# Attention, soft and hard mixture of experts in one kernel: the weight parts' places in the load queue, and half of the r and k rows issued from ScalarE's queue

## The chip, the cores and the metric

The kernel runs on one core of a Trainium2 chip. The metric is device time in microseconds, the median over the runs. All data is float32.

## What is computed

The reference is three stages, the output of each feeding the next (cut to what matters):

```python
# r, k, v: [4 batches, 8 heads, 768 steps, 48]; w, u: [8, 48]
for t in range(S):
    y[:, :, t] = rt @ (state + (u * kt) outer vt)
    state = w * state + kt outer vt
x = y as [3072 tokens, 384]
# soft mixture, 8 experts x 4 slots
logits = x @ phi; d = softmax(logits, over tokens); c = softmax(logits, over slots)
slot_out[e] = relu((d.T @ x)[e] @ w1[e]) @ w2[e]          # w1, w2: [8, 384, 1024], [8, 1024, 384]
x = c @ slot_out
# hard mixture: tokens with x @ w_skip > 0 go to their argmax expert
out = x + gate * relu(x @ w1b[e]) @ w2b[e]
```

## The kernel before, in words

The program is written by hand, engine by engine: each engine has its own list of instructions, and semaphores order them. There is no scheduler; the order in the code is the order on the engine.

The attention stage treats the 768 steps of each batch as 6 chunks of 128, so there are 24 units of work, n = 4c + b (chunk c, batch b). For a unit, GpSimd makes the decayed keys `kt` (L528) and `ks` (L520), VectorE makes the decayed r `rt` (L601), the masked scores `at` (L627) and the products `rk` (L630), and TensorE runs the scores (L1012), what comes from the state (L1032), the scores times v (L1068), the keys times values (L1080), the layout changes (L1091, L1099) and every fourth unit the logits (L1109). ScalarE takes results out of PSUM: `xt` (L845), `dt` (L852), `yt` (L838). The engines work on neighbouring units at the same time: in VectorE's step m stand `rt` of unit m + 1, then `at` and `rk` of unit m; ScalarE's step m has `yt` of unit m - 1.

All loads of this stage after the first units are issued from SyncE's queue, in one loop over n = 4 to 23. For each n it waits until unit n - 4 has freed its buffer (the last of the three waits is `rk` of unit n - 4), and then issues the r and k rows of unit n (`load_raw`: four transfers of 48 rows, k and r of the even heads, k and r of the odd heads, L373 and L374), k by token (`load_nat`, L388, up to n = 19), one part of the soft mixture's first weights (`load_first`, L396 and L399) and v by token (`load_v`, L381). The buffers `raw` hold four units. Both readers of a unit's raw rows wait for all four transfers: `raw_in` at 64 per use.

The soft mixture works on two groups of four experts. The first group's weights, `w1_first` and `w2_first`, come in 16 parts of 768 KB, and TensorE waits for all 16 at once ahead of `first_layer(0)` (L1201). The second group's come later, 1.5 MB each, into buffers that the attention has left: `w1_of[7]`, `[6]`, `[5]` and `[4]` (L429, L437, L441, L444) before `first_layer(1)`.

Of the kernel before, what the change touches and what calls it, by code (L numbers as in the profile page):

```python
# [31 lines left out]
def build(nc, rT, kT, r_nat, k_nat, v_nat, w_col, u_row, phi, w1a, w2a, w_skip, w_gate, w1b, w2b, out):  # L32
    P = 128
    NCHUNK, B, HALVES, D, PAIRS, C = rT.shape
    H = HALVES * PAIRS
    DM = H * D
    KD = DM // P
    TILES = B * NCHUNK
    E, _, F = w1a.shape
    FT = F // P  # L40
    WQ = 4
# [5 lines left out]
    GE = 4  # L47
# [5 lines left out]
    HALF = P // 2  # L53
    NF = 512
    NRAW, NV, NN = 4, 4, 4
    UW = P // PAIRS
    KVN = (NCHUNK - 1) * B
    HB = 4
    AHEAD = HB - 1
    assert C == P and B == GE == REP == P // SLOTS and HALVES == 2  # L60


# [3 lines left out]
    def sb(name, shape, dt=F32):  # L66
        n = 4
        for s in shape[1:]:
            n *= s
        t = nc.alloc_sbuf_tensor_at(name, shape, dt, offset=spot[0])  # L70
        spot[0] += (n + 31) // 32 * 32
        return t
# [45 lines left out]
    r_raw = [raw[:, (b + 1) % NRAW, 0] for b in range(NRAW)]  # L118
    k_raw = [raw[:, (b + 1) % NRAW, 1] for b in range(NRAW)]
# [31 lines left out]
    part = sb("part", [P, KD, P])  # L151
# [68 lines left out]
    with ExitStack() as ctx:  # L220
        def sem(name):
            return ctx.enter_context(nc.semaphore(name))
# [9 lines left out]
        raw_in = [sem(f"raw_in{i}") for i in range(NRAW)]  # L232
        nat_in = [sem(f"nat_in{i}") for i in range(NN)]
        v_in = [sem(f"v_in{i}") for i in range(NV)]
        kt_ready, ks_ready, rt_ready, rk_ready = sem("kt_ready"), sem("ks_ready"), sem("rt_ready"), sem("rk_ready")
# [63 lines left out]
        def back(c, b, k):  # L299

            n = c * B + b - k
            return (*divmod(n, B), n) if n >= 0 else None

        def chunks(eng, step):

            for c in range(NCHUNK):
                for b in range(B):
                    step(c, b)
# [47 lines left out]
        def _(sp):  # L356
# [8 lines left out]
            def load_raw(n):  # L365

                c, i = divmod(n, NRAW)
                sp.wait_ge(rt_ready, n - NRAW + 1)
                sp.wait_ge(kt_ready, n - NRAW + 1)
                sp.wait_ge(rk_ready, n - NRAW + 1)  # L370
                for h in range(HALVES):
                    rows = slice(HALF * h, HALF * h + D)
                    sp.dma_start(k_raw[i][rows], kT[c, i, h]).then_inc(raw_in[i], 16)  # L373
                    sp.dma_start(r_raw[i][rows], rT[c, i, h]).then_inc(raw_in[i], 16)  # L374

            def load_v(n):

                c, b = divmod(n, NV)
                sp.wait_ge(kv_done, n - NV + 1)
                sp.wait_ge(dv_ready, n - NV + 1)  # L380
                sp.dma_start(vn[b][:, 0:DM], v_nat[c, b]).then_inc(v_in[b], 16)  # L381

            def load_nat(n):

                c, b = divmod(n, NN)
                if n >= NN:
                    sp.wait_ge(ks_ready, n - NN + 1)
                sp.dma_start(kn[b][:], k_nat[c, b]).then_inc(nat_in[b], 16)  # L388

            def load_first(n):  # L390

                e, part_of = divmod(n, 4)
                half = part_of % 2
                if part_of < 2:
                    cols = slice(half * KD * F // 2, (half + 1) * KD * F // 2)
                    sp.dma_start(w1_first[:, e].rearrange("p k f -> p (k f)")[:, cols], w1v[e][:, cols]).then_inc(pre_in, 16)  # L396
                else:
                    cols = slice(half * FH * DM, (half + 1) * FH * DM)
                    sp.dma_start(w2_first[:, e].rearrange("p t d -> p (t d)")[:, cols], w2v[e][:, cols]).then_inc(pre_in, 16)  # L399

            end = NCHUNK * B
# [11 lines left out]
            load_nat(3)  # L413
            sp.dma_start(phi_sb[:], phi.rearrange("(k p) s -> p k s", p=P)).then_inc(phi_in, 16)

            taken = 0
            for n in range(NRAW, end):
                load_raw(n)
                if n < KVN:
                    load_nat(n)  # L420
                if taken < 4 * GE and n % 6 != 1:
                    load_first(taken)
                    taken += 1
                if n > NV:
                    load_v(n - 1)
            load_v(end - 1)
            assert taken == 4 * GE, taken
            sp.wait_ge(kv_done, KVN)
            sp.dma_start(w1_of[GE + 3].rearrange("p k f -> p (k f)"), w1v[GE + 3]).then_inc(w1_in[3], 16)  # L429
            sp.dma_start(wr[:, :, 0:E], w_gate.rearrange("(k p) e -> p k e", p=P)).then_inc(wr_in, 16)  # L430
# [395 lines left out]
        def _(act):  # L826
# [6 lines left out]
            def take_y(c, b, n, late):  # L833

                act.wait_ge(y_done, n + 1)
                if late:
                    act.wait_ge(xn_done, n - 1)
                act.activation(yt[b % 2][:].rearrange("p o a c -> p o (a c)"), y_banks, ACT.Copy).then_inc(yt_ready, 1)  # L838

            def take_xt(c, b, n, late, at=XT):  # L840

                act.wait_ge(xt_done, n + 1)
                if late:
                    act.wait_ge(lt_done, c + 1)
                act.activation(xt[b][:].rearrange("p k c -> p (k c)"), bank[at][:, 0:KD * C], ACT.Copy).then_inc(xt_ready, 1)  # L845

            def take_dt(c, b, n):

                act.wait_ge(dt_done, n + 1)
                if n >= 1:  # L850
                    act.wait_ge(dn_done, n)
                act.activation(dt[:], dt_ps, ACT.Copy).then_inc(dt_ready, 1)  # L852

            def take_lt(c):
                act.wait_ge(lt_done, c + 2)
                act.activation(lt[:, c, :], bank[LT][:, 0:P], ACT.Copy).then_inc(lt_ready, 1)

            def step(c, b):
                looped = c > 0
                if three := back(c, b, 3):  # L860
                    take_xt(*three, looped)
                if one := back(c, b, 1):
                    take_dt(*one)
                if looped and b == 3:
                    take_lt(c - 1)
                if one := back(c, b, 1):
                    take_y(*one, looped or b >= 3)

            chunks(act, step)
            last = NCHUNK - 1  # L870
            end = NCHUNK * B
# [7 lines left out]
            for k in range(2):  # L879
                half = slice(k * HC * B, (k + 1) * HC * B)  # L880
# [68 lines left out]
            def high_of_h(f, ng):  # L949
# [3 lines left out]
                if f >= HB:  # L953
                    act.wait_ge(l2_done, ng * (FT - 1) + (f - HB + 1 + AHEAD))
                elif f < HB - 1:
                    act.wait_ge(l2_done, ng * (FT - 1) + (f - HB + 2 + AHEAD))
                else:
# [17 lines left out]
        def _(pe):  # L975
# [305 lines left out]

            pe.sem_inc(l2_done, AHEAD)
            pe.sem_inc(y2_done, GT)
# [85 lines left out]
```

## Time and profile before

| | us |
|---|---|
| median of 3 runs | 331.45 |
| lowest, highest run | 331.3, 332.68 |
| the profiled execution | 330.71 |
| its span, first to last instruction | 329.0 |
| attention, soft mixture's preparation | 0 to about 154 |
| soft and hard mixture | about 154 to 329 |

The profiled execution is 0.74 us below the median. Its span is 1.7 us shorter than its own time. TensorE is busy for 93% of the span.

### The profile page before, as it was taken

The page shows a single profiled execution, that of the slowest core. Times are in us where ns is not written, and L with a number is a line of the kernel's source. Part 1 is how long each engine was busy: PE and PEld are TensorE (multiplying, and loading weights), DVE is VectorE, ACT ScalarE, POOL GpSimd, SP SyncE. Part 2 cuts the span into 40 slices and gives each one's busy share as a digit, 9 for nine tenths or more (in the row PEclk, how much of TensorE's full clock was granted, in tenths as well). Part 3 has the DMA queues.
Part 4 walks back from the last instruction along what each step waited for, and adds up shares of the span by engine and source line. Part 5 has one row for each costly group of instructions (what it writes and reads, how often), then busy time and mean ns, then how long its engine had stood idle before and what let it go on. Part 6 is the DMA issues. An engine that isn't in the chain of part 4 may idle for free.

```text
span 329.0 us, 8737 instructions
## 1 busy us (share of the span) xinstructions
PE 305.1 (93%) x3240; PEld 252.6 (77%) x3241; DVE 184.5 (56%) x442; ACT 82.8 (25%) x171; POOL 56.6 (17%) x54
## 2 busy tenths in 40 slices
PE   7699989899978999979999977999999999999995
PEld 7488867787766877655355746699999999999994
DVE  4789878878767687574123581452525252433533
ACT  1023312221211222321111461433122222222220
POOL 2675442544443421000000000000000000000000
PEclk9879999999999899999999965999999999999999
DMA  6999999999998838755930039910202011020202
GB/s 175 265 278 308 263 258 275 286 270 287 303 271 220 256 93 286 283 228 201 428 142 2 1 117 386 402 55 2 96 0 96 0 44 52 0 96 0 96 0 96
DMA packets 26367, 56.87 MB, mean 173 GB/s; under 512 B 4832, under 2 KB 17632, under 8 KB 25312
## 3 DMA queue, kind: packets, MB, share of 16 engines
q1 hardware_dynamic: 25440, 55.13, 54.7%
q10 hardware_dynamic: 896, 1.31, 1.5%
q8 instruction: 22, 0.36, 0.5%
q14 instruction: 9, 0.07, 0.1%
HBM read 46.99 MB, written 9.44 MB: 172 GB/s over the span
## 4 chain that ended last, share of the span: by engine, by line
PE 84%; DVE 7%; issue 4%; DMA 2%; SPq 1%; ACT 1%; DVEq 0%; ACTq 0%
PE ps L1326 10%; PE ps L1324 10%; PE ps L1325 10%; PE ps L1012 8%; PE ps L1068 8%; PE ps L1091 4%; PE ps L1032 4%; PE ps L1099 3%; PE ps L1307 3%; PE ps L1220 3%; PE ps L1201 3%; PE ps L1080 3%; PE ps L1044 3%; PE ps L987 3%; DMA raw<-rT 2%
## 5 line engine op out<-in xcount | busy, mean ns | idle before, releaser
L803 DVE SCALAR_TENSOR_TENSOR h_lo<-ps,h_hi 128x512 fp32r<-128x512 f32 x48 | 32.6, 690 | 64.3 <-ACT h_hi L959 64.3
L1326 PE MATMUL ps<-w_hi,h_lo 128*128 128x384 f32 x192 | 64.7, 337 | 0.0
L1325 PE MATMUL ps<-w_lo,h_hi 128*128 128x384 f32 x192 | 64.7, 337 | 0.0
L1324 PE MATMUL ps<-w_hi,h_hi 128*128 128x384 f32 x192 | 64.6, 336 | 0.0
L959 ACT ACTIVATE h_hi<-ps 128x512 fp32r<-128x512 f32 x48 | 28.1, 598 | 79.9 <-PE ps L1307 75.0
L528 POOL TENSOR_TENSOR kt<-raw,dec_k 128x512 f32<-128x512 f32 x24 | 34.2, 1426 | 59.8 <-DMA raw<-rT 41.4
L1325 PEld LDWEIGHTS ps<-w_lo,h_hi 128*128 128x128 f32 x192 | 36.0, 188 | 1.5
L1324 PEld LDWEIGHTS ps<-w_hi,h_hi 128*128 128x128 f32 x192 | 36.0, 188 | 1.0 <-issue 0.2
L1326 PEld LDWEIGHTS ps<-w_hi,h_lo 128*128 128x128 f32 x192 | 36.1, 188 | 0.0
L1012 PE MATMUL ps<-rt,kt 48*128 48x128 f32 x384 | 30.2, 296 | 3.9 <-issue 2.7
L1012 PEld LDWEIGHTS ps<-rt,kt 48*128 48x128 f32 x384 | 25.2, 196 | 8.4 <-issue 7.3
L627 DVE TENSOR_TENSOR at<-ps,mask 128x1024 f32<-128x1024 f32 x24 | 29.2, 1218 | 4.2 <-PE ps L1012 4.2
L845 ACT ACTIVATE xt<-ps 128x384 f32<-128x384 f32 x24 | 11.8, 491 | 74.0 <-PE ps L1099 54.3
L1068 PE MATMUL ps<-at,vn 128*64 128x128 f32 x384 | 28.0, 290 | 0.4 <-issue 0.4
L1068 PEld LDWEIGHTS ps<-at,vn 128*64 128x64 f32 x384 | 21.8, 143 | 5.8 <-issue 5.0
L520 POOL TENSOR_TENSOR ks<-kn,dec_n 128x384 f32<-128x384 f32 x20 | 21.6, 1080 | 7.1 <-PE ps L1080 5.2
L987 PE MATMUL ps<-ident 128*128 128x128 f32 x102 | 17.8, 346 | 2.6 <-POOL mask L503 1.8
L592 DVE TENSOR_TENSOR x<-x,ps 128x192 f32<-128x192 f32 x24 | 8.5, 355 | 20.4 <-PE ps L1091 20.3
L601 DVE TENSOR_TENSOR rt<-raw,dec_r 128x512 f32<-128x512 f32 x24 | 18.3, 765 | 2.9 <-DMA raw<-rT 1.8
L630 DVE TENSOR_TENSOR rk<-raw 128x512 f32<-128x512 f32 x24 | 18.8, 783 | 1.3 <-PE ps L1044 1.3
L987 PEld LDWEIGHTS ps<-ident 128*128 128x128 f32 x102 | 16.8, 256 | 3.0 <-POOL mask L503 1.5
L838 ACT ACTIVATE yt<-ps 128x512 f32<-128x512 f32 x24 | 14.3, 598 | 17.8 <-PE ps L1068 17.8
(175 smaller groups left out, 377.2 us busy)
## 6 DMA issues: line engine op xcount, KB each, us to landing
w_first<-w1a SPq DMA_DIRECT2D x8, 768.0 KB, 9.3
w_first<-w2a SPq DMA_DIRECT2D x8, 768.0 KB, 9.8
a_slot<-w1a SPq DMA_DIRECT2D x4, 1536.0 KB, 6.8
x_slot<-w2a SPq DMA_DIRECT2D x3, 1536.0 KB, 10.8
out<-x SPq DMA_DIRECT2D x1, 4608.0 KB, 18.6
out<-x SPq DMA_DIRECT2D x24, 192.0 KB, 1.9
kn<-k_nat SPq DMA_DIRECT2D x20, 192.0 KB, 7.4
raw<-kT SPq DMA_DIRECT2D x40, 96.0 KB, 5.8
```

Of the source, the lines that this page charges most:

```text
L520: pool.tensor_tensor(ks[b % 2][:, :, 0:D], x_heads(kn[b][:]), dec_n[:, :, 0:D], ALU.mult).then_inc(ks_ready, 1)
L528: pool.tensor_tensor(kt[b % 2][:], k_raw[b], dec_k[:], ALU.mult).then_inc(kt_ready, 1)
L627: dve.tensor_tensor(at[i][:], scores.rearrange("p (h c) -> p h c", c=C), bcast(mask[:], 1, H), ALU.mult).then_inc(at_ready, 1)
L630: dve.tensor_tensor(rk[:], r_raw[b], k_raw[b], ALU.mult).then_inc(rk_ready, 1)
L803: dve.scalar_tensor_tensor(out=h_lo[f % HB][:], in0=bank[4 + f % HB], scalar=0.0, in1=h_hi[f % HB][:].bitcast(F32), op0=ALU.max, op1=ALU.s ...
L959: act.activation(h_hi[f % HB][:], bank[4 + f % HB], ACT.Relu).then_inc(hhi_ready, 1)
L987: pe.matmul(bank[on][:, 0:P], ident[:], ident[:], start=True, stop=True)
L1012: last = pe.matmul(scores[:, (h * PAIRS + q) * C:(h * PAIRS + q + 1) * C], kt[i][rows, q, :], rt[i][rows, q, :], start=True, stop=True, sk ...
L1068: last = pe.matmul(y_of(q, h), vn[b][:, v0:v0 + HALF], at[i][:, h * PAIRS + q, :], start=(q < 2 and not with_state), stop=True, skip_group ...
L1324: pe.matmul(bank[t][:, 0:DM], hh, w2_hi[:, f, :], start=(f == 0), stop=False)
L1325: pe.matmul(bank[t][:, 0:DM], hh, w2_lo[:, f, :], start=False, stop=False)
L1326: last = pe.matmul(bank[t][:, 0:DM], hl, w2_hi[:, f, :], start=False, stop=(f == FT - 1))
```

## The change

It does two things to the loads of the attention stage.

The 16 weight parts are given other places. Before, one went with each n from 4 on, except where n mod 6 is 1, in the order w1, w1, w2, w2 of expert 0, then expert 1, and so on: n = 4, 5, 6, 8 to 12, 14 to 18, 20, 21, 22. Now the eight w1 parts go with the even n from 6 to 20, three w2 parts with n = 21, 22, 23, and the last five w2 parts one behind the other after the loop, behind the last `load_v`.

And the k and r rows of the odd heads are issued from ScalarE's queue, behind `yt` in ScalarE's step n - 3; SyncE keeps those of the even heads.

```diff
             def load_raw(n):
                 sp.wait_ge(rk_ready, n - NRAW + 1)
-                for h in range(HALVES):
-                    rows = slice(HALF * h, HALF * h + D)
-                    sp.dma_start(k_raw[i][rows], kT[c, i, h]).then_inc(raw_in[i], 16)
-                    sp.dma_start(r_raw[i][rows], rT[c, i, h]).then_inc(raw_in[i], 16)
+                sp.dma_start(k_raw[i][0:D], kT[c, i, 0]).then_inc(raw_in[i], 16)
+                sp.dma_start(r_raw[i][0:D], rT[c, i, 0]).then_inc(raw_in[i], 16)
...
-            taken = 0
             for n in range(NRAW, end):
                 load_raw(n)
                 if n < KVN:
                     load_nat(n)
-                if taken < 4 * GE and n % 6 != 1:
-                    load_first(taken)
-                    taken += 1
+                if n >= 6 and n % 2 == 0 and n < 6 + 4 * GE:
+                    load_first(1, *divmod(n // 2 - 3, 2))
+                elif n > KVN:
+                    load_first(2, *divmod(n - KVN - 1, 2))
                 if n > NV:
                     load_v(n - 1)
             load_v(end - 1)
-            assert taken == 4 * GE, taken
+            for n in range(end - KVN - 1, 2 * GE):
+                load_first(2, *divmod(n, 2))
...
                 if one := back(c, b, 1):
                     take_y(*one, looped or b >= 3)
+                if NRAW <= c * B + b + AHEAD_RAW < NCHUNK * B:
+                    load_second_half(c * B + b + AHEAD_RAW)
+
+            def load_second_half(n):
+
+                c, i = divmod(n, NRAW)
+                rows = slice(HALF, HALF + D)
+                act.wait_ge(rt_ready, n - NRAW + 1)
+                act.wait_ge(kt_ready, n - NRAW + 1)
+                act.wait_ge(rk_ready, n - NRAW + 1)
+                act.dma_start(k_raw[i][rows], kT[c, i, 1]).then_inc(raw_in[i], 16)
+                act.dma_start(r_raw[i][rows], rT[c, i, 1]).then_inc(raw_in[i], 16)
```

SyncE's queue in the middle of the stage, units 14 and 15, before (`kn` and `vn` are the buffers of k and v by token, `w_first` is `w1_first` or `w2_first`):

```order
L373 DMA raw<-kT 48x512
L374 DMA raw<-rT 48x512
L373 DMA raw<-kT 48x512
L374 DMA raw<-rT 48x512
L388 DMA kn_95<-k_nat 128x384
L396 DMA w_first<-w1a 128x1536
L381 DMA vn_73<-v_nat 128x384
L373 DMA raw<-kT 48x512
L374 DMA raw<-rT 48x512
```

and now:

```order
L372 DMA raw<-kT 48x512
L373 DMA raw<-rT 48x512
L387 DMA kn_95<-k_nat 128x384
L393 DMA w_first<-w1a 128x1536
L380 DMA vn_73<-v_nat 128x384
L372 DMA raw<-kT 48x512
L373 DMA raw<-rT 48x512
L387 DMA kn_96<-k_nat 128x384
L380 DMA vn_74<-v_nat 128x384
```

Two of the four r and k transfers are gone from the queue, and the second of the two units has no weight part.

ScalarE's queue at the first of the moved loads, before:

```order
L852 ACTIVATE dt<-ps 128x128
L838 ACTIVATE yt_66<-ps 128x512
L845 ACTIVATE xt_67<-ps 128x384
L852 ACTIVATE dt<-ps 128x128
L838 ACTIVATE yt_65<-ps 128x512
```

and now:

```order
L850 ACTIVATE dt<-ps 128x128
L836 ACTIVATE yt_66<-ps 128x512
L876 DMA raw<-kT 48x512
L877 DMA raw<-rT 48x512
L843 ACTIVATE xt_67<-ps 128x384
L850 ACTIVATE dt<-ps 128x128
```

The two transfers stand between `yt` of one unit and `xt` of the next step.

SyncE's queue at the end of the stage, before:

```order
L381 DMA vn_74<-v_nat 128x384
L381 DMA vn_75<-v_nat 128x384
L429 DMA a_slot_126<-w1a 128x3072
L430 DMA wr<-w_gate 128x3x8
L432 DMA wr<-w_skip 128x3x1
L437 DMA a_slot_125<-w1a 128x3072
```

and now:

```order
L396 DMA w_first<-w2a 128x1536
L380 DMA vn_74<-v_nat 128x384
L380 DMA vn_75<-v_nat 128x384
L396 DMA w_first<-w2a 128x1536 x5
L427 DMA a_slot_126<-w1a 128x3072
L428 DMA wr<-w_gate 128x3x8
L430 DMA wr<-w_skip 128x3x1
L435 DMA a_slot_125<-w1a 128x3072
```

Five parts stand ahead of the second group's first weights, and one more ahead of v of unit 22.

## Rows read from the trace of the kernel before

**Rows 1.** The page: the span in 40 slices, and the instruction queue

```profile
PEclk9879999999999899999999965999999999999999
DMA  6999999999998838755930039910202011020202
q8 instruction: 22, 0.36, 0.5%
```

**Rows 2.** Stretches: length, busy PE, PEld, DVE, ACT, POOL, clock, DMA share, GB/s

```profile
13.00:41.00 28.00, 27.25 (x407) 22.71 (x406) 24.75 (x41) 7.40 (x17) 16.93 (x14) 0.88 1.07 281
41.00:106.00 65.00, 57.60 (x986) 46.16 (x984) 49.98 (x118) 14.39 (x36) 27.88 (x24) 1.00 1.04 273
117.00:137.00 20.00, 19.98 (x323) 15.30 (x320) 14.80 (x30) 5.99 (x16) 3.22 (x2) 1.00 0.62 198
```

**Rows 3.** TensorE's timeline: start, length, idle time ahead in brackets

```profile
48.80 0.44 PE L1032 MATMUL ps<-rt,state 48*64 48x128 f32 x4 [1.62 <-issue]
87.98 0.71 PE L1109 MATMUL ps<-xt,phi_sb 128*32 128x128 f32 x17 [0.33 <-issue]
96.48 0.67 PE L1080 MATMUL ps<-vn,ks 128*64 128x48 f32 x15 [1.71 <-issue]
105.36 1.10 PE L1012 MATMUL ps<-rt,kt 48*128 48x128 f32 x9 [1.58 <-issue]
```

**Rows 4.** The same view as Rows 2, between ends of idle times

```profile
48.80:57.10 8.30, 7.86 (x123) 6.08 (x122) 6.36 (x13) 1.93 (x5) 2.23 (x2) 1.00 1.06 272
65.36:80.10 14.74, 14.11 (x246) 11.56 (x245) 11.90 (x26) 3.95 (x10) 7.35 (x7) 1.00 1.06 280
```

**Rows 5.** The chain that ended last, around 107

```profile
106.46 0.83 PE ps L1099 x3
107.87 1.67 PE ps L1068 x16
118.57 1.02 PE ps L1068 x16
122.43 0.48 PE ps L1099 x3
123.27 1.02 PE ps L1068 x16
```

**Rows 6.** DMA issues: KB each, us from issue to landing

```profile
w_first<-w1a SPq DMA_DIRECT2D x8, 768.0 KB, 9.3
raw<-kT SPq DMA_DIRECT2D x40, 96.0 KB, 5.8
vn<-v_nat ACTq DMA_DIRECT2D x4, 192.0 KB, 5.7
raw<-rT ACTq DMA_DIRECT2D x2, 128.0 KB, 3.4
```

**Rows 7.** Timeline: one unit's way through VectorE, ScalarE and SyncE's queue

```profile
40.07 0.68 DVE L630 TENSOR_TENSOR rk<-raw 128x512 f32<-128x512 f32 x1
40.85 0.33 SPq L373 DMA_DIRECT2D raw<-kT  x1
42.86 0.69 DVE L601 TENSOR_TENSOR rt<-raw,dec_r 128x512 f32<-128x512 f32 x1
45.49 0.60 ACT L838 ACTIVATE yt<-ps 128x512 f32<-128x512 f32 x1 [0.34 <-PE ps L1068]
55.53 0.49 ACT L845 ACTIVATE xt<-ps 128x384 f32<-128x384 f32 x1 [2.70 <-PE ps L1099]
```

**Rows 8.** SyncE's queue at the end of the attention stage, timeline

```profile
117.83 5.05 SPq L381 DMA_DIRECT2D vn<-v_nat  x2
138.70 0.33 SPq L444 DMA_DIRECT2D a_slot<-w1a  x1
```

**Rows 9.** The stretch of the x_slot loads, and the chain at first_layer

```profile
154.00:162.00 8.00, 8.00 (x80) 3.19 (x80) 1.40 (x2) 1.68 (x3) 0.00 (x0) 1.00 0.98 417
154.07 10.53 PE ps L1201 x96
```

More of the change, by code:

```diff
@@ L59, in build @@
     AHEAD = HB - 1
+    AHEAD_RAW = NRAW - 1
     assert C == P and B == GE == REP == P // SLOTS and HALVES == 2
@@ L388, in load_nat, with load_first @@
                 sp.dma_start(kn[b][:], k_nat[c, b]).then_inc(nat_in[b], 16)
[L390 to L394, printed above, removed]
+            def load_first(part, e, half):
+                if part == 1:
                     cols = slice(half * KD * F // 2, (half + 1) * KD * F // 2)
```

## The prediction

> **What bounds the kernel now.** I read the page's slices first. TensorE's clock is at its full level nearly throughout, and the DMA engines are full from the start of the attention stage to about 107 us, where the digits fall [rows 1]. So two things could bound this stage, TensorE or the loads, and the view by stretches says how they share it. From 41 to 106 us TensorE is busy for 57.60 of 65.00 us and the DMA share is 1.04 at 273 GB/s. From 117 to 137 us the DMA share is 0.62 and TensorE is busy for 19.98 of 20.00 us [rows 2]. The stage runs without a hole where the DMA engines have room, and loses 7.40 us where they have none.
>
> Next, where the 7.40 us lie. TensorE's timeline has them in seven pieces of 0.33 to 1.71 us, four of which are shown, and each is put down to "issue": no semaphore was late [rows 3]. Several sit inside a run of equal matmuls (4 of 16 L1032 left, 9 of 16 L1012 left), where no wait stands in the code. The stretches between two ends of such pieces hold 123 + 122 = 245 records of TensorE, and over a piece that was skipped 246 + 245 = 491, twice that [rows 4]. A hole can thus come only once in a fixed number of TensorE instructions. The instruction queue moved 22 packets and 0.36 MB, 16 KB each [rows 1]. I read the holes as TensorE arriving at the end of a block of instructions before the next block, a 16 KB packet on the same DMA engines, has come. The trace shows no request time of a block, so this is an inference, from the spacing, the size, and the absence of holes at share 0.62.
>
> After the hole that ends at 105.36 us the clock falls to half, 1.2 GHz (digits at 98 to 115 us [rows 1]): L1068 takes 1.67 us for 1.02, L1099 0.83 for 0.48 [rows 5]. TensorE had stood idle 1.71 us and 1.58 us within the 9 us ahead of this [rows 3]. The price is 0.65 + 0.35 = 1.0 us.
>
> **Part 1, the weight parts.** A unit loads four pieces of 96 KB, k and v by token at 192 KB each, and with a weight part 768 KB more [rows 6]: 0.79 MB without a part, 1.57 MB with one. At 273 GB/s [rows 2] that is 2.9 and 5.8 us. TensorE's unit is 4.70 us (L1068 at 118.57 and 123.27 [rows 5]). Before, five units in six bring a part, so the loads of those need 5.8 us each while TensorE needs 4.70: the engines stay backlogged. After, two units bring 2.36 MB, 8.6 us of transfer in 9.4 us of TensorE. The backlog drains in every pair, and the most that can stand in the queue is about one unit with its part, 5.8 us.
>
> So I expect the seven holes to go nearly all. What is left of them I bound by 0 (none, as at 117 to 137 us) and 7.40 (all). I take the two smallest, 0.33 and 0.44 (the stretch 48.80 to 57.10 has 7.86 busy of 8.30), 0.8 us, since at a share near 0.9 the state is nearer to 0.62 with its zero than to a backlog that never drains. The clock's fall should go with the holes ahead of it: -1.0 (bounds 0 and -1.0).
>
> Nothing else on TensorE's path gets longer by this part. Six transfers more than before now stand near the end: the five parts behind `load_v`, and a w2 part with each of units 21 to 23. At the end the queue gets 5 parts (3.9 MB) and `w1_of[7]` (1.6 MB) at once, where L381's second transfer has ended now, 122.9 us [rows 8], less some 7 us of gain, 116. The rate with such large pieces lies between 273 and the 417 GB/s of the x_slot loads [rows 9]. The 5.5 MB are through between 129 and 136 us, and three more `w1_of` of 1.6 MB, of which the last is issued at 138.70 now [rows 8] and then at 132, between 141 and 153 us. The parts are wanted at 154.07 [rows 9] less 7, 147 us, and `w1_of[4]` behind `first_layer(0)`, half of the 10.53 us later, 152 us. At the slow rate the last would be 1 us late; at the fast rate, which is the nearer one as these are the same sizes of transfer, there is no wait. I take 0.
>
> What the five parts can cost is a hole of their own, as a block of instructions then meets up to 5.5 MB. Bounds: 0, and 5.5 MB at 417 GB/s, 13.2 us, less the 8.3 us that a block lasts [rows 4], plus 1.7 us, the largest hole [rows 3], for a block that was late already: 6.6 us. TensorE had no hole from 117 to 137 us, with two loads of 1.5 MB in it [rows 2], so I take one hole of mean size, 7.40 / 7, 1.1 us.
>
> **Part 2, half of the r and k rows from ScalarE's queue.** It adds 40 transfers there, two a step, and takes 40 from SyncE's. The semaphores they wait for are those of unit n - 4, and ScalarE comes to them behind `yt` of unit n - 4, which TensorE made with that unit's `at`, and with its `rk` before it: they never wait. Their issue takes about 0.8 us (0.33 for one on SyncE [rows 7], about 0.4 for the other). Behind them stands `xt` of the next step, ahead of which ScalarE waits 2.70 us for TensorE [rows 7]. So the issue costs 0; without that wait it would be 0.8 us a step.
>
> The halves are issued later than now, though. SyncE issues unit 10's at 40.85, right behind `rk` of unit 6, which ends at 40.75; `yt` of unit 6 ends at 46.09 [rows 7]. That is 5.3 us later, and they are all issued by 46.9. VectorE wants them for `rt` of unit 10, two units and a bit behind the `rt` at 42.86 (that is unit 8's [rows 7]): 42.86 + 9.40 = 52.3 us where nothing stalls. So the window from issue to use shrinks to 5.4 us. Landing took 3.4 us (128 KB) and 5.7 us (four of 192 KB behind one another) from ScalarE's queue in the start, and 5.8 us from SyncE's backlogged one [rows 6]. Two pieces of 96 KB in a queue with nothing else, beside a queue that drains, are nearest to 3.4. I take 0, and bounds of 0 and, if they stand behind a full 5.8 us and land 2 us after that in 7.8 (the first 64-row pieces needed 3.4), 2.4 us late. Lateness is paid once in the four units of the loop from `yt` of unit n - 4 to `yt` of unit n, 5 times over 20 units: 12.0 us.
>
> The Trainium skill (DMA: Bandwidth & Descriptors, Rules for kernel authors) says that spreading DMAs over issuing engines gives no bandwidth, since all run on the same 16 DMA engines, and saves only issue time. By that rule part 2 is worth nothing in itself, and by my rows too: the sum credits it with 0.
>
> **The sum.** -7.4 (holes) + 0.8 (left) - 1.0 (clock) + 1.1 (one hole at the end) = -6.5 us. From the profiled execution's 330.71 that gives 324.2; it lies 0.74 below the median, so I forecast 331.45 - 6.5 = 324.9 us.
>
> **The rivals.**
> *Part of the gain.* A block of instructions that is asked for while a part is under way still comes late: half of the units have one. For it: holes came also at 87.98 with 0.33, so lateness is graded. Against: before, it took a standing backlog. Half the holes stay and the clock falls once, 331.45 - 3.7 + 1.1 = 328.9 us.
>
> *It changes nothing.* The holes hang on the block's own latency under any traffic, or move behind the five parts: the bound of 6.6 us there in place of 1.1 gives 324.9 + 5.5 = 330.4, and holes that all stay 331.5. For it: the last large hole came as the digits were already falling (share 0.8 from 98 us on [rows 1, 3]). The Trainium skill (DMA: Bandwidth & Descriptors, Queues, rings and completion order) has each DMA engine take turns between its queues packet by packet; by this a block would wait for one packet of each queue and not for the backlog, and a second busy queue would make that longer, not shorter, so the time would be about 331.5 us. No request time in the trace decides it. I take 331 us.
>
> *Slower.* The halves from ScalarE land too late. Place: VectorE at `rt`, with `at` and so TensorE's L1068 behind it. VectorE's work is nearly as long as TensorE's unit, so it can't catch up (49.98 of 65 us busy with the holes in [rows 2]; 24.75 of 28 before them). Price: by the bound above 12.0 us, 324.9 + 12.0 = 336.9. It decides from 6.5 / 5 = 1.3 us late, landing in 6.7 us. Against: 3.4 and 5.7 us [rows 6] with the DMA engines full.
>
> **How the numbers follow.** Chances: forecast 0.56, part of the gain 0.22, nothing 0.12, slower 0.10. The forecast's own range is 322.9 (no hole left anywhere, 331.45 - 8.4, less the 0.15 between the lowest run and the median) to 327. The range I give runs from 322.9 to 330.2, through the second case with its mean and its upper half, and leaves out the third and fourth. A measurement of this kernel tells about 0.5%, 1.7 us: faster 0.78, same 0.12, slower 0.10.
>
> **What would show it.** In the new profile: holes of "issue" on TensorE between 41 and 106 us of under 2 us in sum; a DMA share there of 0.85 to 0.95 in place of 1.04; no half clock around 100 us; `rt` of VectorE with no wait for a DMA; ScalarE's `xt` still waiting for TensorE with over 1 us in the middle; `first_layer(0)` starting near 147 to 148 us without a wait for weights. I am wrong if the holes stay at a share below 1 (then it isn't the backlog), if a hole of several us stands between 115 and 137 us (the five parts), or if VectorE waits at L601's line for the raw rows.

## The result: 320.0 us, 3.6% faster, and more than forecast

The changed kernel takes 319.99 us (median of 10 runs, 318.4 to 324.8), the one before on the same chips 331.93 us (10 runs, 330.52 to 333.89). The ratio is 0.9641, with a 95% interval of 0.9607 to 0.9675. The forecast was 324.9 us in 322.9 to 330.2: the direction was right, and the size was not.

The profiled execution of the changed kernel took 320.36 us, against 330.71 before: 10.35 us less. The medians are 11.94 us apart; the other 1.6 us lie in executions that no trace shows. The accounting below is for the two profiled ones. Ratios are formed from each kernel's fast executions alone, as some executions of one and the same kernel take some per cent longer, and in three of the experiments below (ScalarE's queue alone, half parts, split parts) it is such a longer one that was traced: 335.07, 337.43 and 342.39 us.

The page after, the slices that answer to [rows 1]:

```profile
PEclk9879999999999999999999678999999999999999
DMA  6978988878989969989700089700202020020202
```

The DMA row is no longer a wall of nines in the attention stage, and behind the start the clock has no dip before 177 us. The stretches, as in [rows 2] (length, busy PE, PEld, DVE, ACT, POOL, clock, DMA share, GB/s):

```profile
13.00:41.00 28.00, 27.08 (x406) 22.36 (x405) 25.07 (x41) 7.49 (x17) 16.97 (x13) 0.88 0.93 245
41.00:106.00 65.00, 64.59 (x1145) 52.83 (x1147) 55.44 (x131) 17.06 (x43) 33.17 (x27) 1.00 0.87 250
106.00:127.00 21.00, 20.97 (x342) 16.14 (x339) 16.31 (x34) 6.12 (x16) 3.20 (x3) 1.00 0.86 312
```

From 41 to 106 us TensorE is now busy for 64.59 us, where it had 57.60, and its records in the stretch rose from 986 to 1145. The DMA share fell from 1.04 to 0.87. One hole is left on TensorE's timeline, where [rows 3] had four of seven:

```profile
89.74 0.67 PE L1090 MATMUL ps<-vn,ks 128*64 128x48 f32 x15 [0.41 <-issue]
```

Where the time came from is read from the chain. Before, around the hole at 47.17 us (start, length, what):

```profile
46.59 0.58 PE ps L1032 x12
47.17 1.62 issue
48.80 0.44 PE ps L1032 x4
49.23 1.09 PE ps L1012 x16
```

And after, the same place:

```profile
46.84 0.60 PE ps L1042 x16
47.44 1.09 PE ps L1022 x16
```

The sixteen matmuls from the state take 0.60 us undisturbed. With the hole they take 49.23 - 46.59 = 2.64 us. So this hole cost 2.04 us, though TensorE is listed as idle for 1.62. The rest lies in the matmuls beside the hole: the twelve before it are listed with 0.58 us, where three quarters of 0.60 are 0.45, and the four after it with 0.44, where a quarter is 0.15. I read that as TensorE's pipeline running empty and filling again, since a matmul beside a hole has no neighbour to overlap with. Worked out in the same way, from the start of one run of matmuls to that of the next and against a unit without a hole, the seven holes cost 2.04, 0.66, 1.44, 0.85, 0.71, 1.96 and 2.22 us, 9.9 us in sum, for 7.4 us of listed idle time. The half clock cost 3.09 us for L1099, L1044 and L1068, which take 1.86 at full clock: 1.2 us. The one hole after cost 0.66 us. 9.9 + 1.2 - 0.7 = 10.4 us, and that is the whole difference of the spans, 329.0 - 318.6.

The end of the stage (in SyncE's queue, the five parts) and the start of the second stage (in TensorE's chain):

```profile
112.78 3.84 SPq L396 DMA_DIRECT2D w_first<-w2a  x5
143.94 10.53 PE ps L1211 x96
```

The parts were issued at 112.8 us, and from 112 to 127 us TensorE was busy for 14.97 of 15.00 us. `first_layer(0)` starts 10.1 us earlier than before [rows 9], runs into `first_layer(1)` with no break, and waits for no weight.

### The profile page after: what moved, and what is told of

The parts are those of the page before. It is cut to its first block, busy times and chain, and to the rows that moved or that the text cites. A ratio compares the mean times of both kernels' runs of the same rounds, so it can differ in the third digit from the quotient of the medians.

```text
span 318.6 us, 8757 instructions
## 1 busy us (share of the span) xinstructions
PE 301.5 (95%) x3240; PEld 250.8 (79%) x3241; DVE 184.6 (58%) x442; ACT 82.7 (26%) x171; POOL 58.1 (18%) x54
## 4 chain that ended last, share of the span: by engine, by line
PE 84%; DVE 8%; issue 3%; DMA 2%; SPq 1%; ACT 1%; DVEq 0%; ACTq 0%
PE ps L1334 11%; PE ps L1336 11%; PE ps L1335 10%; PE ps L1078 8%; PE ps L1022 8%; PE ps L1101 4%; PE ps L1042 4%; PE ps L1317 3%; PE ps L1230 3%; PE ps L1109 3%; PE ps L1211 3%; PE ps L1090 3%; PE ps L997 3%; PE ps L1054 2%; DMA raw<-rT 2%
## 5 line engine op out<-in xcount | busy, mean ns | idle before, releaser
L1022 PE MATMUL ps<-rt,kt 48*128 48x128 f32 x384 | 29.0, 292 | 1.7 <-POOL kt L526 0.9
L1022 PEld LDWEIGHTS ps<-rt,kt 48*128 48x128 f32 x384 | 24.3, 194 | 5.9 <-issue 4.0
L843 ACT ACTIVATE xt<-ps 128x384 f32<-128x384 f32 x24 | 11.8, 491 | 65.1 <-PE ps L1109 47.6
L1078 PE MATMUL ps<-at,vn 128*64 128x128 f32 x384 | 27.1, 285 | 0.0
L518 POOL TENSOR_TENSOR ks<-kn,dec_n 128x384 f32<-128x384 f32 x20 | 22.7, 1137 | 3.9 <-ACT dec_n L829 2.0
L599 DVE TENSOR_TENSOR rt<-raw,dec_r 128x512 f32<-128x512 f32 x24 | 19.8, 824 | 2.7 <-DMA raw<-rT 2.7
L628 DVE TENSOR_TENSOR rk<-raw 128x512 f32<-128x512 f32 x24 | 18.0, 751 | 0.3 <-PE ps L1054 0.3
L1317 PE MATMUL ps<-c,g 128*128 x48 | 17.5, 402 | 0.0
```

Source lines behind the costliest of these rows:

```text
L518: pool.tensor_tensor(ks[b % 2][:, :, 0:D], x_heads(kn[b][:]), dec_n[:, :, 0:D], ALU.mult).then_inc(ks_ready, 1)
L1022: last = pe.matmul(scores[:, (h * PAIRS + q) * C:(h * PAIRS + q + 1) * C], kt[i][rows, q, :], rt[i][rows, q, :], start=True, stop=True, sk ...
L1078: last = pe.matmul(y_of(q, h), vn[b][:, v0:v0 + HALF], at[i][:, h * PAIRS + q, :], start=(q < 2 and not with_state), stop=True, skip_group ...
L1317: pe.matmul(bank[4 + f % HB], g4[:, f * P:(f + 1) * P], c4[:, bass.ds(start, GN)], start=True, stop=True).then_inc(l1_done, 1)
```

## The experiments

### One part of the change at a time

Only the weight parts moved; all four r and k transfers stay on SyncE's queue:

```diff
-                if taken < 4 * GE and n % 6 != 1:
-                    load_first(taken)
-                    taken += 1
+                if n >= 6 and n % 2 == 0 and n < 6 + 4 * GE:
+                    load_first(1, *divmod(n // 2 - 3, 2))
+                elif n > KVN:
+                    load_first(2, *divmod(n - KVN - 1, 2))
```

> The weight parts stand at their new places, and all four r and k transfers of a unit are back on SyncE's queue. If the holes come from the bytes that stand in the queues (theory: load), this has nearly the whole gain: holes of issue on TensorE from 41 to 106 us of under 1 us in sum, 320 to 322 us. If they come from the many small transfers of SyncE's queue, of which the change took a third away (rival: queue), most holes stay, 5 us or more, and the time is 328 to 331 us.

320.75 us (4 runs), ratio 0.9715 (0.9640 to 0.9789). Not one hole of "issue". Its stretch from 41 to 106 us:

```profile
41.00:106.00 65.00, 65.00 (x1161) 53.36 (x1154) 54.83 (x137) 17.09 (x43) 32.95 (x25) 1.00 0.83 250
```

Only ScalarE's queue, with the weight parts at their old places (the second hunk of the change, `load_second_half`, and two of the four transfers taken out of `load_raw`):

> The odd heads' r and k rows come from ScalarE's queue, and the weight parts stand at their old places, five units in six. By the load theory the DMA engines stay full (share 1.04 or more), the holes stay at 6 to 8 us in sum and the time is 330 to 333 us; ScalarE's halves may then land late and VectorE wait for them at rt, which would add to it. By the queue rival the holes go, 322 to 326 us.

331.28 us (10 runs, 325.45 to 335.07 and one of 962.52), ratio 0.9938 (0.9847 to 1.0029): no measurable difference. The stretch, its largest hole, and VectorE's waits for raw rows (us in total, times, longest):

```profile
41.00:106.00 65.00, 59.95 (x1035) 48.44 (x1034) 52.43 (x121) 15.74 (x39) 37.33 (x25) 1.00 1.06 273
```

```profile
111.76 0.30 PE L1055 MATMUL ps<-rk,u_pair 128*32 128x128 f32 x1 [2.28 <-issue]
```

```profile
DVE rt L600 <- DMA raw<-rT: 13.5, 14, 2.1
```

Six holes with 7.3 us of idle time are left (the last, of 2.28 us, behind 106 us), against seven with 7.4 before. The weight parts bring the gain; what the queue adds to it can't be told from nothing. The slower rival's mechanism is real in this kernel: ScalarE's halves come late and VectorE waits 14 times, 13.5 us in sum, where before it waited once, 1.8 us. Between 20 and 127 us these waits are 11.8 us, and 0.4 us in the changed kernel, whose queues drain. The time hardly shows them: TensorE waited once for VectorE's `at`, 1.27 us at 27.45. The load theory stands, the queue rival falls.

### Are the holes ends of instruction blocks?

The kernel before, `keep_warm(20)` at TensorE's start made `keep_warm(28)`.

> The kernel before with 8 more small warm-up matmuls at TensorE's start, where it waits anyway: 32 more instructions (a weight load and a matmul in two passes each) ahead of everything. If the holes are ends of instruction blocks, each comes 32 instructions earlier in the program: the first large one, now after 12 of the 16 L1032 of a unit, stands among the L1091 just before, and the stretches between holes still hold 245 instructions or a multiple. If they belong to places in the program (a unit, a wait), they stay where they are. Time as before, 330 to 334 us.

331.11 us (one run). TensorE's timeline around the second hole of this kernel, which answers to the first in [rows 3]:

```profile
46.31 0.44 PE L1091 MATMUL ps<-ident,yt 128*128 128x128 f32 x2
48.30 0.38 PE L1091 MATMUL ps<-ident,yt 128*128 128x128 f32 x2 [1.55 <-issue]
48.52 0.27 PE L1053 MATMUL ps<-ident,dt 128*128 128x128 f32 x1
48.72 0.67 PE L1032 MATMUL ps<-rt,state 48*64 48x128 f32 x16
```

And two stretches between its holes:

```profile
48.30:56.34 8.04, 7.70 (x123) 5.91 (x123) 7.62 (x19) 1.75 (x4) 2.68 (x2) 1.00 1.07 264
56.34:72.15 15.81, 13.76 (x247) 11.21 (x246) 12.73 (x30) 3.58 (x9) 6.69 (x6) 1.00 1.05 270
```

The hole stood behind 12 of the 16 matmuls of L1032; it now stands behind 2 of the 4 of L1091. Between the two places lie 2 + 1 + 12 matmuls with their weight loads, 30 records, for the 32 instructions put in ahead. The spacing is still 246 and twice that. So a hole belongs to a place in the instruction stream and not to the program's waits.

The traces hold more than the prediction used: the packets of the instruction queue have a time each. Before, between 46.10 and 47.30 us, where the first hole of [rows 3] begins:

```profile
q8 instruction: 1, 0.02, 5.8%
```

This packet runs from 46.14 to 47.24 us, and the hole from 47.17 to 48.80. Before, all seven holes end 1.33 to 1.57 us behind the end of such a packet. So do the 27 holes of "issue" in the other traces, 1.28 to 1.85 us behind. The late block is therefore seen, and not only inferred.

The wait can be read as well, though the moment of the request is not in the trace. Take the start of the first matmul behind the end of a block as the moment when TensorE crosses into the next. Before, the packet started 5.2 to 6.4 us behind the crossing of the end ahead of it at the seven holes, and 3.0 us at the end that passed without a hole (72.3 us). It then takes 1.0 to 1.3 us, and TensorE goes on some 1.4 us later, while a block without a hole lasts 6.5 to 7.6 us. The Trainium skill (Runtime: NRT & Kernel Launch, Instruction fetch mechanics) says that an engine's instructions come in 16 KiB blocks of 256 through a DMA queue of its own, and that crossing from one to the next is mostly hidden. The spacing and the packets agree. The hiding did not hold at seven ends of blocks in this stage, with the DMA engines full.

This kernel's dip of the clock is elsewhere too: the largest hole, 2.06 us, ends at 72.15 us, and the clock is at half from 72.4 to 75.9 us; there is none near 106 us. In the kernel with ScalarE's queue alone the dip begins at 113 us, behind the hole of 2.28 us that ends at 111.76.

### What fills the DMA engines: bytes, transfers or time?

Half parts of 64 rows at the old places, same number of transfers as before:

```diff
-                    load_first(taken)
+                    load_first(taken // 2, slice(HALF * (taken % 2), HALF * (taken % 2 + 1)))
...
+            for m in range(2 * GE, 4 * GE):
+                load_first(m)
```

> The kernel before, same loop, same number of transfers per unit at the same places, but each weight transfer in the attention stage has half the rows (384 KB); the last eight parts stand whole behind the last load of v. Units five in six bring 1.18 MB, 4.3 us at 273 GB/s against TensorE's 4.70. If bytes per unit make the holes, they go (under 1 us in sum) and the time is 320 to 322 us. If the number of transfers per unit makes them, they stay (5 us or more), 328 us or more.

337.57 us (4 runs, 331.65 to 337.95), the kernel before 333.02 beside it (328.6 to 335.96). And the parts at their new places, each in four transfers of 32 rows (`for q in range(4)`, rows 32q to 32q + 32 of the same columns):

> The kernel with the weight parts at their new places and all r and k rows on SyncE's queue, each part in four transfers of 32 rows: the same bytes, and 8 transfers a unit in the mean in place of 5. If bytes make the holes: none or little (under 1 us), 320 to 322 us. If the number of transfers does: holes of 5 us or more, 328 us or more.

337.56 us (4 runs, 329.97 to 342.39). I had expected the holes of at least one of these two to go. The shortest executions, 331.65 and 329.97 us, are no faster than the kernel before beside them either. The stretches from 41 to 106 us, first the half parts, then the split parts:

```profile
41.00:106.00 65.00, 56.99 (x915) 45.56 (x915) 48.70 (x110) 13.40 (x34) 27.97 (x24) 0.94 1.05 210
```

```profile
41.00:106.00 65.00, 61.12 (x988) 49.60 (x986) 48.38 (x118) 14.58 (x36) 28.30 (x23) 0.92 1.07 214
```

In both the share is at its full level, and the rate is 210 and 214 GB/s in place of 273. A transfer of 64 or 32 rows keeps the engines busy longer for the same bytes. At 210 GB/s the 1.18 MB of a unit with a half part take 5.6 us, and at 214 the 2.36 MB of a pair with a split part 11.0: over TensorE's 4.70 and 9.4. So neither experiment told bytes from transfers: both changed a third thing, the time a byte takes. (The clock's dips, at 0.94 and 0.92 in these rows, add to their times.) The next two hold it fixed, with pieces of all 128 rows, cut by columns.

The parts at their new places, each in four transfers of a quarter of its columns (the w1 parts shown, the w2 parts likewise):

```diff
+                    for q in range(4):
+                        cols = slice((4 * half + q) * KD * F // 8, (4 * half + q + 1) * KD * F // 8)
```

> The weight parts at their new places, all r and k rows on SyncE's queue, each part in four transfers of all 128 rows and a quarter of its columns: 8 transfers a unit in the mean (before the change 6.8), 1.5 KB a row. At the measured 0.10 us for a 1.5 KB packet the pair of units asks about 0.93 of the DMA engines' time. If the share of the engines' time decides, there are holes of 0 to 1.5 us in sum and the time is 319 to 323 us. If the number of transfers decides, holes of 5 us or more, 328 us or more.

320.59 us (4 runs), ratio 0.9613 (0.9523 to 0.9703).

```profile
41.00:106.00 65.00, 65.00 (x1165) 53.37 (x1166) 56.62 (x138) 17.08 (x43) 32.40 (x26) 1.00 0.96 249
```

And a half part's columns at each old place, whole parts behind:

> The kernel before with a transfer at each of its old places (five units in six), each of 128 rows and half a part's columns, and eight whole parts behind the last load of v. The number of transfers per unit in the stage is that of the kernel before; the packets stay quick, so the share should be about 0.85 where half parts of 64 rows had 1.05. If the share decides: holes under 1 us, 319 to 322 us. If the number of transfers decides: 328 us or more.

322.64 us (4 runs), ratio 0.9723 (0.9666 to 0.9781); 319 to 322 was expected.

```profile
41.00:106.00 65.00, 65.00 (x1160) 53.16 (x1157) 54.89 (x135) 17.22 (x44) 33.12 (x26) 1.00 0.79 227
```

No hole in either. More transfers per unit than before the change (8 for 6.8) make none at share 0.96; the old number of transfers at the old places makes none at 0.79. The clearest pair is the half parts by rows and by columns: the same bytes, the same number of transfers, the same places, and 8.1 us of holes at share 1.05 against none. Over all these kernels the holes go with the share and not with bytes or transfers: 7.4 us at 1.04, 7.3 at 1.06, 8.1 at 1.05, 6.4 at 1.07 (7.3 and 6.4 with one hole behind 106 us), and at 0.96 and below never more than one hole, of 0.41 or 0.56 us, but for the kernel with a part in two units of three.

The mean over 65 us hides what a block meets, though: the one hole of 0.56 us followed a wait with the share at 1.08 (60 to 65 us, mean 0.81), the two of 0.41 us waits with it at 0.93 and 0.97. And a full share alone does not make a hole: before, the end at 72.3 us passed without a hole with the share at 1.07 from 68 to 73 us.

The next kernel stands at the edge, the kernel before with a part in two units of three (`n % 3 != 0`, the last two behind the loop):

> The kernel before with a weight part in two units of three (n mod 3 not 0), so 14 parts in the stage and two behind it. Three units bring 3.93 MB, 14.4 us at 273 GB/s against 14.1 us of TensorE: just at the edge. Load theory: the backlog is shorter than before but hardly drains; holes of 1 to 4 us in sum, 322 to 328 us, between the kernels before and after. If only the exact old places matter, either end.

323.62 us (4 runs, 318.63 to 324.48). Its two holes in the stage:

```profile
46.23 0.43 PE L1033 MATMUL ps<-rt,state 48*64 48x128 f32 x4 [0.20 <-issue]
54.81 0.44 PE L1069 MATMUL ps<-at,vn 128*64 128x128 f32 x4 [0.71 <-issue]
```

```profile
41.00:106.00 65.00, 64.09 (x1137) 52.15 (x1136) 53.60 (x130) 17.10 (x43) 32.33 (x26) 1.00 0.96 272
```

0.91 us of holes is a little below the 1 to 4 expected; both come early, where the share of the slices is still full.

### A long queue at the end

The changed kernel with all eight w2 parts behind the last load of v.

> The changed kernel with all eight w2 parts behind the last load of v instead of three with units 21 to 23 and five behind: 6.3 MB at once. A block of instructions that waited behind everything queued would come 15 us late and cost a hole of 6 us or more between 112 and 135 us: 326 us or more. If a block waits only for a turn of each queue, there is no such hole; the second group's weights come later, and first_layer(1) may wait for them by 0 to 3 us: 320 to 323 us.

319.94 us (4 runs), ratio 0.9674 (0.9592 to 0.9755). SyncE's queue there, and TensorE beside it:

```profile
111.69 4.07 SPq L396 DMA_DIRECT2D w_first<-w2a  x8
```

```profile
112.00:126.00 14.00, 13.97 (x224) 10.69 (x221) 9.59 (x16) 4.67 (x13) 1.28 (x1) 1.00 0.99 388
```

With 6.3 MB queued at once and the engines full at 388 GB/s, TensorE crosses an end of a block, at 117.8 us, and shows no hole (this kernel's only one, 0.56 us, ends at 67.75). That block had come at 109.4 to 110.9 us, ahead of the eight parts; the one that met them is the next, and its packet started at 119.95 us, 2.1 us behind the crossing, with a DMA share of 1.03 from 117 to 120 us and parts landing up to 15.1 us behind their issue. A block therefore does not wait behind everything that is queued. The Trainium skill (DMA: Bandwidth & Descriptors, Queues, rings and completion order) has each DMA engine take turns between its queues; this agrees with it. Why a block waits 5.2 to 6.4 us in the middle of the stage before the change, where the engines are as full but the transfers smaller, is not settled by these runs.

### Versions to choose from

> All r and k rows on SyncE's queue, w1 parts with the even units, all eight w2 parts behind the last load of v: the least load in the stage of all versions. No hole expected in the attention stage or behind it; 319 to 321 us, not to be told from the changed kernel or a little below it.

322.61 us (4 runs, 321.59 to 323.48), ratio 0.9749 (0.9634 to 0.9864). One hole of 0.41 us, at 88.74, at a mean share of 0.77 (0.97 from 81.6 to 86.1 us, while that block waited). Expected was none, and 319 to 321.

> The changed kernel again, on the same chip and against the same runs as the next one: 319 to 321 us, with 0 to 1 hole.

321.88 us (4 runs), ratio 0.9660 (0.9601 to 0.9718), a little above the expected 319 to 321.

> Only the weight parts moved, again: if ScalarE's queue is worth nothing, within 0.5% of the changed kernel on this chip; if it is worth something, over 1.6 us slower than it.

321.45 us (4 runs), ratio 0.9681 (0.9629 to 0.9734). Moving only the weight parts gives the same within what these runs can tell. The profiled spans are 318.6 and 321.2 us with ScalarE's queue and 317.5 and 317.1 us without it, which hints that it costs about a microsecond, but the medians don't bear that out. None of the versions beats the changed kernel beyond the intervals.

## Why the prediction was right and wrong

**What bounds the stage** was read rightly: TensorE, with holes where the DMA engines are full. The inference that the holes are ends of instruction blocks is now shown by the shift, and by the packets of the instruction queue, which end 1.3 to 1.9 us ahead of each hole's end.

**Part 1, the mechanism.** Right: a part in every second unit lets the queues drain, the share fell to 0.87 (0.85 to 0.95 forecast), one hole of 0.41 us was left (0.8 forecast), no half clock stands around 100 us. That transfer time per unit is what counts, 5.8 us against 4.70, and not the bytes as such, the half parts by rows and by columns show.

**Part 1, the size.** This is the step that failed. The term "-7.4 (holes)" took their price as TensorE's idle time, 7.4 us, and this was also the outer bound from which the low end of the range was made (7.4 + 1.0). A hole costs its idle time and 0.2 to 0.6 us more in the matmuls beside it: 9.9 us for seven. A check that needs no single hole: from the block's end at 40.3 us to the one at 113.6, ten blocks, the kernel before takes 73.28 us and the one with parts in four columns, which has no hole, 62.14 for the same matmuls. The 11.14 us are the 9.9 and the clock's 1.2. The clock term was 1.0 for 1.2 measured, since L1044 was left out. The low end, 322.9, was therefore no bound: with 9.9 + 1.2 in place of 7.4 + 1.0 it is 320.2, and the measured 319.99 is 0.2 us from it.

**Part 1, the end of the stage.** Also wrong in size: one hole at 1.1 us was put down to the five parts, and none came, not with eight parts either. The worst case, a block behind 5.5 MB, rested on blocks waiting behind all that is queued, and the run with eight parts shows that they don't. The weights' arrival was right: no wait at `first_layer`. That it would start at 147 to 148 us was not: it starts at 143.94, early by what the holes gave back beyond the forecast.

In sum: -9.9 + 0.7 - 1.2 + 0 = -10.4 in place of -7.4 + 0.8 - 1.0 + 1.1 = -6.5.

**Part 2.** Worth 0, as forecast, as far as the runs can tell: the queue alone has ratio 0.9938 with 1 inside an interval that reaches down to 0.9847, and the changed kernel with and without it has 321.88 and 321.45 us on one chip. A detail of its timing was wrong. I had ScalarE's transfers issued behind the end of `yt`. They are issued 0.08 us behind its start:

```profile
45.75 0.60 ACT L836 ACTIVATE yt<-ps 128x512 f32<-128x512 f32 x1 [0.34 <-PE ps L1078]
45.83 0.32 ACTq L876 DMA_DIRECT2D raw<-kT  x1
46.18 0.45 ACTq L877 DMA_DIRECT2D raw<-rT  x1
```

That gives 0.5 us more room than the 5.4 us worked out in [rows 7]. In the changed kernel these transfers land in 3.0 us (k) and 5.0 us (r), against 6.0 and 8.1 us with the weights at their old places.

**The rivals.** "Part of the gain" is out, with one hole of seven left. "It changes nothing" is out, and its argument that a second busy queue makes a block later found no support: 7.3 us of holes with it, 7.4 without. "Slower" named a real wait, at `rt`, that comes with a backlog which the other part of the change removes.

## What to carry to other kernels

When an engine shows "issue" holes at equal distances in its instruction count, and only while the DMA engines' share is at 1, suspect late instruction blocks, and look whether a packet of the instruction queue ends just ahead of each hole's end (1.3 to 1.9 us here). Then thin out the transfers that have time, until each unit's transfer time is below the unit's compute time, and put the rest where the engines idle. Price such a hole from the chain, from the start of the run of work it cuts to the start of the next, against a run without one, and not by the listed idle time. When transfers are split for an experiment, cut by columns and keep all 128 rows, or the split changes the rate too.

## What the runs showed of the hardware

A block of TensorE's instructions came as one 16 KB packet that took 1.0 to 1.3 us in this stage before the change (up to 1.5 with half parts), and where TensorE stood waiting it went on 1.3 to 1.9 us behind the packet's end. With the engines full the packet started up to 7.7 us behind the crossing of the end before (half parts); with room in them as little as 0.5 us (half columns).

A weight transfer of 64 or 32 rows held the DMA engines for longer per byte: 210 and 214 GB/s at a share of 1.05 to 1.07. With the same bytes at the same places in transfers of 128 rows, the half columns moved 227 GB/s at 0.79 and the quarter columns 249 at 0.96. The Trainium skill (DMA: Bandwidth & Descriptors, Rules for kernel authors) advises one transfer over all 128 partitions in place of two over halves, because they share the same engines; here halves were not just no gain: for each share of the engines' time they moved 200 GB/s where half columns moved 287, about 30% less.

ScalarE's DMA instructions behind an activation were issued 0.08 to 0.09 us after that activation's start, not after its end.

TensorE's clock fell to 1.2 GHz at each of the six holes of over 2 us, at the latest 1.8 us behind its end (2.06 us with the shifted blocks, 2.28 us with ScalarE's queue alone, 3.55 and 2.06 us with half parts, 2.09 and 2.54 us with split parts), behind the pair of 1.71 and 1.58 us before the change, and once behind one of 1.38 us (split parts). In the kernels with no hole or none over 0.8 us it stayed at 2.4 GHz from 24 to 127 us.
